# The work area of SBUF moved by 128 bytes against the weights

## The chip, the cores and the metric

The kernel runs on one core of a Trainium2 chip. The metric is the time of one execution on the device in microseconds (us). A second number, the span, runs from the first to the last instruction in the profile of one execution.

## The reference, cut to what matters

Three layers follow each other: a decaying linear attention, a feed-forward layer with an ELU, and a feed-forward layer with a softmax-gated activation and a layer norm.

```python
for t in range(S):                      # B, H, S, D = 4, 8, 768, 64
    state = gamma * state + k_t v_t^T
    y_t = scale * q_t state
x = y as (3072 tokens, 512)
h = x @ w_in                            # 512 x 2048
g = where(h > 0, h, exp(min(h, 0)) - 1)
x = g @ w_out                           # 2048 x 512
h = x @ w_in2                           # 512 x 1024
solu = h * softmax(h)
ln = (solu - mean) / sqrt(var + 1e-6) * g_ln
out = ln @ w_out2                       # 1024 x 512
```

## The kernel before

The kernel has three stages, and every engine runs its own instruction list, in an order that is written out by hand; semaphores join them.

**Attention.** The 3072 tokens are cut into 48 units: 4 batches, 6 chunks of 128 tokens, 2 groups of four heads. SP loads one unit (512 KB, 4096 bytes in each of 128 partitions) into one of four slots of `tiles`. The load of a slot waits for `unit_done` of the unit that used it last. TensorE makes the scores (`scores`, L366), then, in `attend`, the part from the state (L384, moving operand `qd`, stationary operand `state`), the part within the chunk (L390) and the new state (L398). These are plain float32 products.

**First feed-forward layer** (`ffn_block`). Six blocks of 512 tokens. For each of 16 slices `f` of 128 hidden columns, `up` makes h in 12 matmuls and `down` adds to the output in 12. A float32 product is made out of three products of the type float32r: the high part of the activations with the high and with the low part of the weights, and the low part of the activations with the high part of the weights. So a slice is 24 matmuls of 512 moving columns, each with its own load of 128x128 weights: L431, L432, L437 in `up` and L451, L452, L455 in `down`. Here the activations (`x_hi`, `x_lo`, `g_hi`, `g_lo`) are the moving operand and the weights (`w_hi`, `w_lo`) the stationary one. ScalarE and VectorE make the ELU and the high and low parts of a slice while TensorE is at others.

**Second feed-forward layer** (`tile_step`). 24 tiles of 128 tokens. `norm_transposes` is 8 transposes (L497, the operands are `ident` and `e3`), `solu_up` is 2 x 12 matmuls (L481 to L483) with the activations `x2_hi`, `x2_lo` stationary and the weights moving, `solu_down` is 24 matmuls (L510 to L512) with `n_hi`, `n_lo` stationary and the weights moving. For tile 0 `solu_up` takes `first_hi` and `first_lo` in place of `x2_hi` and `x2_lo`.

**Where things lie.** In each partition of SBUF the regions follow each other from byte 16512: the constants (640 bytes; `ident` is their first), `xT`, the region of `w_hi` (65,536 bytes), the region of `w_lo` (the same) and last the work area. All of them but the constants begin at a multiple of 256. The work area holds `tiles`, `qd`, `A`, the masks, `state`, `state_d` in the first stage, `x_hi`, `x_lo`, `e`, `g_hi`, `g_lo` in the second, and `x2_hi`, `x2_lo`, `e3` in the third, with `stats` and its like behind them. `first_hi`, `first_lo`, `n_hi` and `n_lo` lie in the region of `w_hi`, over weights that are no longer needed, and `y_sb` in that of `w_lo`. Every tile of weights begins at a multiple of 512 from its region's start, every moving operand of 512 columns at a multiple of 2048 from that of its own.

Of the kernel before, what the change touches and what calls it, by code (L numbers as in the profile page):

```python
# [47 lines left out]
def build(nc, units, w1, w_in2, w_out2, g_ln, tables, out):  # L48
# [4 lines left out]
    with ctx:  # L53
# [3 lines left out]
        def region(nbytes):  # L57
            at = top[0]
            top[0] += nbytes
            return at  # L60

        def place(name, cols, dt, at):
            return nc.alloc_sbuf_tensor_at(name, [P, cols], dt, offset=at)
# [2 lines left out]
        XT_AT = region(KD * TOK * 4)  # L66
        WHI_AT = region(NW1 * 512 * 4)
        WLO_AT = region(NW1 * 512 * 4)
        WORK_AT = region(0)
        assert WORK_AT % 256 == 0  # L70


        xT = place("xT", KD * TOK, f32, XT_AT)[:, :].rearrange("p (k t) -> p k t", k=KD)
# [13 lines left out]

        stats = place("stats", 12, f32, WORK_AT + 28672)
        bn = place("bn", 12, f32, WORK_AT + 28736)
        mv = place("mv", 2, f32, WORK_AT + 28800)  # L90


        at = WORK_AT
        tiles = place("tiles", TILE_SLOTS * UT, f32, at)[:, :].rearrange("p (s c) -> p s c", s=TILE_SLOTS)
# [18 lines left out]

        at = WORK_AT
        x_hi = place("x_hi", KD * TB, f32r, at)[:, :].rearrange("p (k t) -> p k t", k=KD)
# [846 lines left out]
```

How the kernel before makes its waits and increments, by code:

```python
        @block.sync  # L215
# [5 lines left out]
                sp.dma_start(w_raw[:, f, :], w1[:, f, :]).then_inc(w_raw_in[f], 16)  # L221
                sp.dma_start(w_raw[:, NF1 + f, :], w1[:, NF1 + f, :]).then_inc(w_raw_in[f], 16)
            def load_early_chunk(n):
                f, part = n // 2, n % 2 * NF1
                sp.dma_start(w_raw[:, part + f, :], w1[:, part + f, :]).then_inc(w_raw_in[f], 16)
            sp.dma_start(tiles[:, 0, 0:2 * PG * C], units[0, 0, :, 0:2 * PG * C]).then_inc(first_qk_in, 16)
            sp.dma_start(tiles[:, 0, 2 * PG * C:UT], units[0, 0, :, 2 * PG * C:UT]).then_inc(tile_in[0], 16)
            sp.wait_ge(first_qk_in, 16)
            load_tile(0, 1)
            for i in range(2, TILE_SLOTS):
                sp.wait_ge(tile_in[i - 2], 16)
# [4 lines left out]
            def sequence(b, last):  # L239
                for i in range(UNITS):
                    if i + TILE_SLOTS < UNITS or not last:
                        sp.wait_ge(unit_done, 1 + b * UNITS + i + 1)
                        load_tile(b + (i + TILE_SLOTS) // UNITS, (i + TILE_SLOTS) % UNITS)
                    if last and i < 2 * EARLY:
                        load_early_chunk(i)
# [3 lines left out]
            sequence(B - 1, True)  # L250
            for f in range(EARLY, NF1):
                load_weights(f)
            sp.wait_ge(h_done, (NB - 1) * NF1 + W4)
            for k in range(KD):
                sp.dma_start(w_raw[:, W3 + 2 * k:W3 + 2 * k + 2, :],
```

## Time and profile before

| | |
|---|---|
| time, median of 3 runs | 926.67 us (924.86 to 928.87) |
| time of the profiled execution | 926.35 us |
| its span | 924.5 us |
| TensorE busy, share of the span | 98% |
| VectorE, ScalarE, GpSimd busy | 45%, 37%, 12% |
| mean granted clock of TensorE | 0.998 |

Matmuls are pipelined and their ends are modelled, so the busy time of TensorE says only that it had work. The time that one matmul costs is read from the distance between two starts.

### The profile page before, as it was taken

The page shows a single profiled execution, that of the slowest core. Times are in us where ns is not written, and L with a number is a line of the kernel's source. Part 1 is how long each engine was busy: PE and PEld are TensorE (multiplying, and loading weights), DVE is VectorE, ACT ScalarE, POOL GpSimd, SP SyncE. Part 2 cuts the span into 40 slices and gives each one's busy share as a digit, 9 for nine tenths or more (in the row PEclk, how much of TensorE's full clock was granted, in tenths as well). Part 3 has the DMA queues.
Part 4 walks back from the last instruction along what each step waited for, and adds up shares of the span by engine and source line. Part 5 has one row for each costly group of instructions (what it writes and reads, how often), then busy time and mean ns, then how long its engine had stood idle before and what let it go on. Part 6 is the DMA issues. An engine that isn't in the chain of part 4 may idle for free.

```text
span 924.5 us, 13461 instructions
## 1 busy us (share of the span) xinstructions
PE 907.8 (98%) x4910; PEld 751.0 (81%) x4910; DVE 416.9 (45%) x826; ACT 346.0 (37%) x625; POOL 112.4 (12%) x147
## 2 busy tenths in 40 slices
PE   8999899999999999999999999999999999999998
PEld 5777788888888888888888888888888888888887
DVE  3555754433224222422332233246766665566663
ACT  2443665544334333433443344345222222222222
POOL 3555400000000000000000000014111111111110
PEclk9999999999999999999999999999999999999999
DMA  7777950000000000000000000310000000000000
GB/s 240 230 243 245 314 224 1 1 0 1 1 1 0 0 0 0 0 0 0 0 0 0 0 1 0 114 46 23 12 23 23 23 23 23 23 23 23 23 23 35
DMA packets 17818, 45.26 MB, mean 49 GB/s; under 512 B 2304, under 2 KB 2432, under 8 KB 17792
## 3 DMA queue, kind: packets, MB, share of 16 engines
q1 hardware_dynamic: 17072, 44.12, 13.9%
q10 hardware_dynamic: 720, 0.79, 0.3%
q8 instruction: 17, 0.28, 0.1%
q14 instruction: 9, 0.07, 0.0%
HBM read 38.61 MB, written 6.29 MB: 49 GB/s over the span
## 4 chain that ended last, share of the span: by engine, by line
PE 90%; DMA 7%; issue 1%; DVE 1%; ACT 0%; POOL 0%; SPq 0%; DVEq 0%; POOLq 0%; ACTq 0%
PE ps L431 9%; PE ps L452 9%; PE ps L432 9%; PE ps L437 9%; PE ps L451 9%; PE ps L455 9%; DMA tiles<-units_dram 6%; PE ps L510 5%; PE ps L512 5%; PE ps L511 5%; PE ps L482 4%; PE ps L481 4%; PE ps L483 4%; PE ps L497 2%; PE ps L366 2%; PE ps L390 2%
## 5 line engine op out<-in xcount | busy, mean ns | idle before, releaser
L634 DVE SCALAR_TENSOR_TENSOR e<-e,ps 128x512 f32<-128x512 f32 x96 | 66.0, 687 | 210.0 <-ACT e L810 210.0
L431 PE MATMUL ps<-x_hi,w_hi 128*128 128x512 f32 x384 | 149.5, 389 | 0.0
L432 PE MATMUL ps<-x_hi,w_lo 128*128 128x512 f32 x384 | 149.4, 389 | 0.0
L451 PE MATMUL ps<-g_hi,w_hi 128*128 128x512 f32 x384 | 149.4, 389 | 0.0
L452 PE MATMUL ps<-g_hi,w_lo 128*128 128x512 f32 x384 | 149.4, 389 | 0.0
L455 PE MATMUL ps<-g_lo,w_hi 128*128 128x512 f32 x384 | 149.4, 389 | 0.0
L639 DVE TENSOR_TENSOR g_lo<-e,g_hi 128x512 fp32r<-128x512 f32 x96 | 68.4, 712 | 121.7 <-ACT g_hi L816 121.5
L808 ACT ACTIVATE e<-ps 128x512 f32<-128x512 f32 x96 | 57.3, 597 | 157.5 <-PE ps L437 156.8
L816 ACT ACTIVATE g_hi<-e 128x512 fp32r<-128x512 f32 x96 | 60.7, 632 | 129.1 <-PE ps L455 119.6
L437 PE MATMUL ps<-x_lo,w_hi 128*128 128x512 f32 x384 | 102.6, 389 | 0.0
L431 PEld LDWEIGHTS ps<-x_hi,w_hi 128*128 128x128 f32 x384 | 72.1, 188 | 15.1 <-issue 0.2
L452 PEld LDWEIGHTS ps<-g_hi,w_lo 128*128 128x128 f32 x384 | 72.1, 188 | 15.0
L437 PEld LDWEIGHTS ps<-x_lo,w_hi 128*128 128x128 f32 x384 | 72.1, 188 | 14.9
L432 PEld LDWEIGHTS ps<-x_hi,w_lo 128*128 128x128 f32 x384 | 72.1, 188 | 14.9
L455 PEld LDWEIGHTS ps<-g_lo,w_hi 128*128 128x128 f32 x384 | 72.1, 188 | 14.9
L451 PEld LDWEIGHTS ps<-g_hi,w_hi 128*128 128x128 f32 x384 | 72.0, 188 | 15.0
L510 PE MATMUL ps<-w_hi,n_hi 128*128 128x512 f32 x192 | 75.0, 390 | 0.4 <-DVE n_lo L676 0.4
L512 PE MATMUL ps<-w_hi,n_lo 128*128 128x512 f32 x192 | 74.8, 390 | 0.0
L511 PE MATMUL ps<-w_lo,n_hi 128*128 128x512 f32 x192 | 74.7, 389 | 0.0
L481 PE MATMUL ps<-w_hi,x_hi 128*128 128x512 f32 x184 | 73.5, 399 | 0.0
L482 PE MATMUL ps<-w_lo,x_hi 128*128 128x512 f32 x184 | 71.7, 390 | 0.0
L483 PE MATMUL ps<-w_hi,x_lo 128*128 128x512 f32 x184 | 71.7, 390 | 0.0
(73 smaller groups left out, 1124.0 us busy)
## 6 DMA issues: line engine op xcount, KB each, us to landing
tiles<-units_dram SPq DMA_DIRECT2D x47, 512.0 KB, 4.2
w_raw<-w_dram SPq DMA_DIRECT2D x32, 256.0 KB, 6.1
out_dram<-y_sb SPq DMA_DIRECT2D x24, 256.0 KB, 2.0
w_raw<-w_in_dram SPq DMA_DIRECT2D x4, 512.0 KB, 5.0
w_raw<-w_out_dram SPq DMA_DIRECT2D x4, 512.0 KB, 3.3
mask_and_q_decay<-tables_dram ACTq DMA_DIRECT2D x3, 256.0 KB, 4.8
tiles<-units_dram SPq DMA_DIRECT2D x2, 256.0 KB, 3.2
ident<-tables_dram SPq DMA_DIRECT2D x1, 64.0 KB, 5.1
```

Of the source, the lines that this page charges most:

```text
L431: nc.tensor.matmul(bank, hi, x_hi[:, k, :], start=(k == 0), stop=False)
L432: nc.tensor.matmul(bank, lo, x_hi[:, k, :], start=False, stop=False)
L437: last = nc.tensor.matmul(bank, hi, x_lo[:, k, :], start=False, stop=(k == KD - 1))
L451: nc.tensor.matmul(ps[:, 4 + m, :], hi, g_hi[:, f % 2, :], start=(f == 0), stop=False)
L452: nc.tensor.matmul(ps[:, 4 + m, :], lo, g_hi[:, f % 2, :], start=False, stop=False)
L455: last = nc.tensor.matmul(ps[:, 4 + m, :], hi, g_lo[:, f % 2, :], start=False, stop=(f == NF1 - 1))
L481: nc.tensor.matmul(bank, x_h[:, k, :], hi, start=(k == 0), stop=False)
L482: nc.tensor.matmul(bank, x_h[:, k, :], lo, start=False, stop=False)
L483: last = nc.tensor.matmul(bank, x_l[:, k, :], hi, start=False, stop=(k == KD - 1))
L510: nc.tensor.matmul(bank, n_hi[:, par, f, :], hi, start=(f == 0), stop=False)
L511: nc.tensor.matmul(bank, n_hi[:, par, f, :], lo, start=False, stop=False)
L512: last = nc.tensor.matmul(bank, n_lo[:, par, f, :], hi, start=False, stop=(f == NF2 - 1))
```

## The change

The work area begins 128 bytes later. Its address is then 128 modulo 256, and that of the weights stays at 0 modulo 256. All tiles of the work area move by the same 128 bytes, and no instruction is added, removed or reordered.

```diff
@@ -66,8 +66,8 @@
         XT_AT = region(KD * TOK * 4)
         WHI_AT = region(NW1 * 512 * 4)
         WLO_AT = region(NW1 * 512 * 4)
-        WORK_AT = region(0)
-        assert WORK_AT % 256 == 0
+        WORK_AT = region(128) + 128
+        assert WORK_AT % 256 == 128 and WHI_AT % 256 == 0
```

## Rows read from the trace of the kernel before

**Rows 1.** The page: busy share and instructions, busy and clock in 40 slices.

```profile
PE 907.8 (98%) x4910; PEld 751.0 (81%) x4910; DVE 416.9 (45%) x826; ACT 346.0 (37%) x625; POOL 112.4 (12%) x147
...
PE   8999899999999999999999999999999999999998
...
PEclk9999999999999999999999999999999999999999
```

**Rows 2.** The page: the chain that ended last, shares by engine.

```profile
PE 90%; DMA 7%; issue 1%; DVE 1%; ACT 0%; POOL 0%; SPq 0%; DVEq 0%; POOLq 0%; ACTq 0%
```

**Rows 3.** The chain's pieces (start us, length us, what): `up` of two slices.

```profile
128.40 0.91 PE ps L437 x4
...
623.44 0.91 PE ps L437 x4
```

**Rows 4.** Windows, TensorE only: length, busy (count), clock, DMA share, GB/s.

```profile
128.38:623.43 495.05, 495.05 (x2186) 1.00 0.02 8
```

**Rows 5.** Groups by line and form: busy us, mean ns, idle before.

```profile
L431 PE MATMUL ps<-x_hi,w_hi 128*128 128x512 f32 x384 | 149.5, 389 | 0.0
...
L510 PE MATMUL ps<-w_hi,n_hi 128*128 128x512 f32 x192 | 75.0, 390 | 0.4 <-DVE n_lo L676 0.4
...
L481 PE MATMUL ps<-w_hi,x_hi 128*128 128x512 f32 x184 | 73.5, 399 | 0.0
...
L497 PE MATMUL ps<-ident,e 128*128 128x128 f32 x192 | 24.8, 272 | 0.0
```

**Rows 6.** Timeline of TensorE's weight loads (start us, length us): one in `up`.

```profile
399.79 0.19 PEld L432 LDWEIGHTS ps<-x_hi,w_lo 128*128 128x128 f32 x1
```

**Rows 7.** Timeline of TensorE's matmuls: the one that runs then.

```profile
399.78 0.39 PE L431 MATMUL ps<-x_hi,w_hi 128*128 128x512 f32 x1
```

**Rows 8.** The bfloat16 warm-up: its durations (min/median/max ns), and its last two matmuls.

```profile
L404 PE MATMUL ps<-warm x14: 379/634/634, 1.3 to 6.5; 128*128 128x512 bf16 x14
...
6.24 0.59 PE L404 MATMUL ps<-warm 128*128 128x512 bf16 x2
```

**Rows 9.** Timeline of matmuls: the start of the first feed-forward layer.

```profile
115.74 0.39 PE L432 MATMUL ps<-x_hi,w_lo 128*128 128x512 f32 x1
...
116.90 0.39 PE L431 MATMUL ps<-x_hi,w_hi 128*128 128x512 f32 x1
```

**Rows 10.** State products (durations; three on the timeline), and eight transposes on the timeline.

```profile
L384 PE MATMUL ps<-qd,state x160: 275/275/580, 13.7 to 114.6; 128*128 128x128 f32 x160
...
21.74 0.50 PE L384 MATMUL ps<-qd,state 128*128 128x128 f32 x3
...
684.69 1.03 PE L497 MATMUL ps<-ident,e 128*128 128x128 f32 x8
```

**Rows 11.** The chain's pieces in the attention: loads of units.

```profile
by line: PE ps L431 9.4%; PE ps L452 9.4%; PE ps L432 9.4%; PE ps L437 9.4%; PE ps L451 9.4%; PE ps L455 9.4%; DMA tiles<-units_dram 6.3%; PE ps L510 4.5%; PE ps L512 4.5%; PE ps L511 4.5%; PE ps L482 4.3%; PE ps L481 4.3%; PE ps L483 4.3%;
...
23.24 4.52 DMA tiles<-units_dram
30.17 3.90 DMA tiles<-units_dram
```

**Rows 12.** Groups on ScalarE and VectorE in one stretch of `ffn_block`.

```profile
L816 ACT ACTIVATE g_hi<-e 128x512 fp32r<-128x512 f32 x65 | 41.1, 632 | 92.6 <-PE ps L455 86.5 <-DVE e L634 6.0
L810 ACT ACTIVATE e<-e 128x512 f32<-128x512 f32 x65 | 41.1, 632 | 2.1
L808 ACT ACTIVATE e<-ps 128x512 f32<-128x512 f32 x64 | 38.3, 598 | 112.2 <-PE ps L437 111.6
...
L634 DVE SCALAR_TENSOR_TENSOR e<-e,ps 128x512 f32<-128x512 f32 x65 | 44.7, 687 | 153.3 <-ACT e L810 153.3
L639 DVE TENSOR_TENSOR g_lo<-e,g_hi 128x512 fp32r<-128x512 f32 x64 | 44.3, 692 | 87.4 <-ACT g_hi L816 87.4
```

**Rows 13.** Windows of the second layer, all engines: busy (count), clock, DMA.

```profile
700.00:900.00 200.00, 200.00 (x954) 167.12 (x953) 120.89 (x272) 55.53 (x101) 30.25 (x34) 1.00 0.06 22
```

## The prediction

> **What bounds the kernel.** I read the page first: TensorE has work in 98% of the span at the full clock from end to end [rows 1], and the chain of work that ended last lies 90% on TensorE and 7% on DMA [rows 2]. The busy share does not say whether a matmul could be cheaper, so the next thing to read is the distance between starts. In the chain, the last four matmuls of `up` (L437 x4) stand at 128.40 us and, 91 slices of 24 matmuls later, at 623.44 us [rows 3]: 495.04 us for 2184 matmuls, 226.67 ns each, and TensorE is never without work in that stretch [rows 4]. The number is the same over the whole stretch; what ScalarE, VectorE or the DMA queues do in it leaves no mark. 512 columns at 2.4 GHz, the higher of the clock's two levels, are 213.3 ns. So each matmul costs 13.3 ns more than its columns. The last two matmuls of the bfloat16 warm-up, of 512 columns too, lie much closer: together 0.59 us, less one matmul's 0.379 us, leaves about 216 ns between starts [rows 8] (426.67 ns would be the lower clock, so this pair ran at the upper one). The feed-forward matmuls pay about 10.7 ns more than that pair.
>
> **Where the 10.7 ns could be.** The load of the next weights begins with the matmul that runs: the load for L432 at 399.79 us, under the matmul of L431 that started at 399.78 us [rows 6, 7]. So all through the matmul two streams read SBUF: 2048 bytes of the moving operand in a partition, and 512 bytes of weights. In the warm-up they read bfloat16, half the bytes. A second thing in the trace says that the two disturb each other: at the start of the first layer there are five distances from 115.74 to 116.90 us, 232 ns each on average [rows 9], with the same operands; after that they fall into 227 ns and stay. Nothing but the relative timing of loads and matmuls differs. So the surcharge depends on how the two streams lie to each other, and is 13 ns in the settled state and 19 ns off it. Whether it depends on the addresses the trace can't show: all 2304 matmuls of the first layer have both operands at 0 modulo 256.
>
> One pair of operands does differ by 128 today: `ident` is at 128 modulo 256 and `e3` at 0. Eight transposes of 128 columns take 1.03 us; less the length of one, 0.272, this is 0.758 for seven distances, 108 ns each [rows 5, 10], against 2 x 53.3 = 106.7 ns for two passes of 128 columns. Three state products with both operands at 0 take 0.50 us; less the length of one, 0.275, this is 0.225 for two distances, 112 ns each at the same number of columns and passes [rows 10]. The pair of unlike addresses has the smaller surcharge, 2 against 5 ns. It is weak evidence, since the two are different kinds of product.
>
> **The change part by part.** No instruction is added. Four things could move.
>
> (a) The matmuls whose two operands now lie 128 apart: six lines like L431 with 384 each [rows 5], 2304, and L481 to L483 with 184 each, 552; together 2856. The price of one has to be bounded from both sides: below, by the columns alone, 213.3 ns, which is -13.3 ns each or -38.1 us; above, by the worst average that the trace shows for this form, 232 ns [rows 9], +5.3 ns or +15.1 us. The nearest row for two streams that don't meet is the warm-up pair, 216 ns [rows 8]: -10.7 ns, -30.5 us. Nothing excludes zero. I take -10.7 ns, for these reasons: the surcharge exists, it depends on how the streams lie to each other, both streams start together at the same address modulo 256 today, and the one pair that starts half of 256 apart has almost none.
>
> (b) The matmuls that don't change their relation: L510 to L512 (both operands in the weights' regions), 576, the 24 with `first_hi` and `first_lo`, and all products of the attention, whose two operands are both in the work area and both move. Nothing. These are the control within the kernel: L510 to L512 must stay at 227 ns.
>
> (c) The transposes, whose two operands become alike: 192 by at most 112 - 108 = 4 ns, 0 to +0.8 us. I take +0.6.
>
> (d) The loads of the units, whose destination is now at 128 modulo 256. They are 6.3% of the chain, 58 us, or some 14 loads of about 4.2 us [rows 11]. The nearest rows for a load that goes better or worse are loads of the chain, from 3.90 to 4.52 us [rows 11]; half of this spread on 14 loads is 4 us either way, and as there is no row that speaks of addresses, I take nothing.
>
> The Trainium skill, "DMA: Bandwidth & Descriptors", section "How a descriptor splits into AXI transactions", says that a descriptor that doesn't start at a multiple of 256 bytes is cut at the boundaries and pays for an extra piece; for a read of 4096 bytes this is one more in 16. By that page the estimate for 58 us of loads is +3.6 us, if it holds for writes too; no row of this trace bears on it.
>
> What the gain on TensorE meets: a slice falls from 5.44 to 5.18 us. ScalarE needs 0.598 + 0.632 + 0.632 = 1.86 us for it and VectorE 0.687 + 0.692 = 1.38 us [rows 12], so they stay hidden; in the first block the splits of the weights add two more operations of such a size on each and still fit. In the second layer VectorE is busy 120.9 of 200 us [rows 13]; its share would go from 60 to 62%. At the change of layers VectorE, ScalarE and GpSimd convert the next weights, and TensorE waits once for `n_lo` (L510) [rows 5]; a shorter last block could lengthen such waits. I take +0.5 us.
>
> **Sum.** Against the profiled execution's own 926.35 us (span 924.5 us, 1.85 us around it), which is 0.3 below the median of 926.67: 926.35 - 30.5 + 0.6 + 0.5 = 897.0 us.
>
> **The rivals.** *The addresses don't matter (no change).* The surcharge is then one of time or of the type alone: float32r weights take more to load or to hand over. For it: the surcharge is exact and steady at 226.67 ns, and after each disturbance it returns to the same value [rows 3, 9], so a shift of 128 bytes may only move the streams to another place from which they settle in the same state. Against it: the first distances of the layer. Time: 926.35 + 0.6, so 924 to 930 us.
>
> The Trainium skill, "TensorE: Matmul & The Clock Gate", section "Step-by-step: what each phase is for", says that TensorE has two independent read ports to SBUF and that loading the next weights takes no bandwidth from the matmul. By that rule this rival is right and the time stays at 927 us. The trace does not agree with it fully: matmuls of one form lie 227 and 232 ns apart while weights are being loaded.
>
> *The streams meet more often (slower).* The settled state of today is the lowest that the trace shows for this form, and the disturbed ones are all worse [rows 9]. If the shift puts the streams into such a relation for good, each of the 2856 matmuls costs 232 ns: +5.3 x 2856 = +15.1 us, with (c) 942 us. It decides as soon as the settled distance is over 228.3 ns, which is +0.5% of the kernel. For it: a shift in address of 128 bytes is 32 of the 512 columns, 13 ns, a larger shift than those of 1 or 2 ns that already cost 5 ns. Against it: the transposes.
>
> *Half of it (faster, but less).* The two streams run at different rates, so their places drift, and unlike beginnings avoid only part of the meetings: 221 ns, -16 us, 911 us.
>
> **How the numbers follow.** Full gain 0.28 (897 us), half gain 0.14 (911 us), no change 0.27 (927 us), slower 0.31 (942 us, or more). The likeliest side is faster, with 0.42 split over two cases, and its own range is 890 to 918 us. A measurement of this kernel tells 0.5%, 4.6 us, from no change. Faster 0.42, same 0.27, slower 0.31. The range has to hold cases of both signs: from 890 us, the 213.3 ns bound less a little, to 944 us, the slower case with the loads' cost of (d). What is left out is mostly a slower state beyond what the trace shows.
>
> **What would show it.** L437 in the chain: slices 5.18 us apart in place of 5.44. The same 216 ns for L481 to L483, and 227 ns unchanged for L510 to L512. If L510 moves too, the cause isn't the relation of the addresses. The transposes: a length of eight of 1.05 us in place of 1.03. The chain's loads of units: 4.2 us; over 4.5 us would show (d). The prediction is wrong if the slices stay at 5.44 us (the streams settle alike, or never depended on the address), and wrong in sign if they go over 5.48 us.

## The result: slower by 1.8%

| | before | changed |
|---|---|---|
| median | 926.67 us (924.16 to 928.87, 5 runs) | 942.51 us (940.49 to 948.01, 5 runs) |
| ratio, 95% interval | | 1.0178 [1.0148, 1.0207] |
| profiled execution | 926.35 us | 948.01 us (span 946.2) |

The profiled execution of the changed kernel is the longest of its five, 5.5 us over their median. The page has the same shape as before [rows 1, 2]: TensorE has work in 98% of the span, the chain lies on it.

```profile
PE 926.7 (98%) x4910; PEld 755.9 (80%) x4910; DVE 418.9 (44%) x826; ACT 346.1 (37%) x625; POOL 112.0 (12%) x147
...
PE 91%; DMA 7%; issue 1%; DVE 1%; ACT 0%; POOL 0%; SPq 0%; DVEq 0%; POOLq 0%; ACTq 0%
```

So the spacing of matmuls has to say it. From the chain's pieces of the changed kernel (start us, length us), the counterpart of [rows 3]:

```profile
134.21 0.92 PE ps L437 x4
...
647.30 0.94 PE ps L437 x4
```

and the window between them, TensorE only (length, busy, clock, DMA share, GB/s), the counterpart of [rows 4]:

```profile
134.19:647.28 513.09, 513.09 (x2210) 1.00 0.02 7
```

513.09 us for 92 slices of 24 matmuls are 232.4 ns each, against 226.67. The window shows TensorE with work throughout and the clock full: each matmul has become dearer by 5.7 ns. The timeline of the changed kernel shows that the spacing is no longer a constant:

```profile
399.88 0.39 PE L431 MATMUL ps<-x_hi,w_hi 128*128 128x512 f32 x1
400.11 0.40 PE L432 MATMUL ps<-x_hi,w_lo 128*128 128x512 f32 x1
400.35 0.40 PE L431 MATMUL ps<-x_hi,w_hi 128*128 128x512 f32 x1
400.59 0.40 PE L432 MATMUL ps<-x_hi,w_lo 128*128 128x512 f32 x1
400.82 0.39 PE L431 MATMUL ps<-x_hi,w_hi 128*128 128x512 f32 x1
```

0.23 and 0.24 us mix. In this stretch the distances run between 227 and 242 ns and never settle; before, they were 226 or 227 ns for 495 us on end. Where both operands lie in the weights' regions (L510 to L512), the distance is again 227 ns once a group has run for a while (changed kernel):

```profile
690.15 0.39 PE L512 MATMUL ps<-w_hi,n_lo 128*128 128x512 f32 x1
690.38 0.39 PE L510 MATMUL ps<-w_hi,n_hi 128*128 128x512 f32 x1
690.60 0.39 PE L511 MATMUL ps<-w_lo,n_hi 128*128 128x512 f32 x1
690.83 0.39 PE L512 MATMUL ps<-w_hi,n_lo 128*128 128x512 f32 x1
```

The first distances of such a group do change. The 24 matmuls of L510 to L512 for a tile follow those of L481 to L483, which lie at unlike places now. In the group that starts at 698.20 us these distances are 236, 224, 231, 236, 229, 231 and 231 ns before the 227 ns come back; its first three matmuls are

```profile
698.20 0.40 PE L510 MATMUL ps<-w_hi,n_hi 128*128 128x512 f32 x1
698.43 0.39 PE L511 MATMUL ps<-w_lo,n_hi 128*128 128x512 f32 x1
698.66 0.39 PE L512 MATMUL ps<-w_hi,n_lo 128*128 128x512 f32 x1
```

In most groups it is so by turns: seven distances off 227 ns in one, about one in the next. In the kernel before, the median group holds 227 ns from its first distance on. The 23 distances of a group take 5238 ns on average against 5220, so this adds some 0.4 us over the 24 tiles.

The time between the first and the last start of one line gives the loss by layer. The view of one line gives the durations (min/median/max, ns) and the first and the last start (us). For the kernel before it gives L431 from 115.4 to 628.3, which is 512.9 us, and L481 (the 184 with `x2_hi`) from 643.2 to 902.3, 259.1 us. For the changed kernel:

```profile
L431 PE MATMUL ps<-x_hi,w_hi x384: 389/393/506, 120.9 to 646.7; 128*128 128x512 f32 x192
L481 PE MATMUL ps<-w_hi,x_hi x184: 390/394/480, 661.9 to 923.9; 128*128 128x512 f32 x184
```

525.8 us, +12.9, in the first feed-forward layer, and 262.0 us, +2.9, in the second. Together they are 15.8 us (the second number contains the 0.4 us of L510 to L512); the medians differ by 15.84 us. Most of the rest of the profiled execution's excess lies before 120.9 us, in the attention (the first layer began at 115.4 us before); the runs below test whether it belongs to the change.

### The profile page after: what moved, and what is told of

The parts are those of the page before. It is cut to its first block, busy times and chain, and to the rows that moved or that the text cites. A ratio compares the mean times of both kernels' runs of the same rounds, so it can differ in the third digit from the quotient of the medians.

```text
span 946.2 us, 13461 instructions
## 1 busy us (share of the span) xinstructions
PE 926.7 (98%) x4910; PEld 755.9 (80%) x4910; DVE 418.9 (44%) x826; ACT 346.1 (37%) x625; POOL 112.0 (12%) x147
## 4 chain that ended last, share of the span: by engine, by line
PE 91%; DMA 7%; issue 1%; DVE 1%; ACT 0%; POOL 0%; SPq 0%; DVEq 0%; POOLq 0%; ACTq 0%
PE ps L431 9%; PE ps L432 9%; PE ps L455 9%; PE ps L452 9%; PE ps L437 9%; PE ps L451 9%; DMA tiles<-units_dram 6%; PE ps L510 4%; PE ps L512 4%; PE ps L511 4%; PE ps L483 4%; PE ps L481 4%; PE ps L482 4%; PE ps L497 2%; PE ps L366 2%; PE ps L390 2%
## 5 line engine op out<-in xcount | busy, mean ns | idle before, releaser
L431 PE MATMUL ps<-x_hi,w_hi 128*128 128x512 f32 x384 | 151.7, 395 | 0.0
L432 PE MATMUL ps<-x_hi,w_lo 128*128 128x512 f32 x384 | 151.7, 395 | 0.0
L455 PE MATMUL ps<-g_lo,w_hi 128*128 128x512 f32 x384 | 151.7, 395 | 0.0
L452 PE MATMUL ps<-g_hi,w_lo 128*128 128x512 f32 x384 | 151.6, 395 | 0.0
L451 PE MATMUL ps<-g_hi,w_hi 128*128 128x512 f32 x384 | 151.6, 395 | 0.0
L437 PE MATMUL ps<-x_lo,w_hi 128*128 128x512 f32 x384 | 104.8, 395 | 0.0
L431 PEld LDWEIGHTS ps<-x_hi,w_hi 128*128 128x128 f32 x384 | 72.4, 189 | 16.9 <-issue 0.2
L510 PE MATMUL ps<-w_hi,n_hi 128*128 128x512 f32 x192 | 75.3, 392 | 0.1
L512 PE MATMUL ps<-w_hi,n_lo 128*128 128x512 f32 x192 | 75.0, 391 | 0.0
L481 PE MATMUL ps<-w_hi,x_hi 128*128 128x512 f32 x184 | 74.5, 405 | 0.0
L483 PE MATMUL ps<-w_hi,x_lo 128*128 128x512 f32 x184 | 72.7, 395 | 0.0
```

The lines of the kernel that those rows point to most:

```text
L431: nc.tensor.matmul(bank, hi, x_hi[:, k, :], start=(k == 0), stop=False)
L432: nc.tensor.matmul(bank, lo, x_hi[:, k, :], start=False, stop=False)
L437: last = nc.tensor.matmul(bank, hi, x_lo[:, k, :], start=False, stop=(k == KD - 1))
L451: nc.tensor.matmul(ps[:, 4 + m, :], hi, g_hi[:, f % 2, :], start=(f == 0), stop=False)
L452: nc.tensor.matmul(ps[:, 4 + m, :], lo, g_hi[:, f % 2, :], start=False, stop=False)
L455: last = nc.tensor.matmul(ps[:, 4 + m, :], hi, g_lo[:, f % 2, :], start=False, stop=(f == NF1 - 1))
```

## The experiments

Theory R: what counts is where the running matmul's moving operand lies against the weights, modulo 256. Theory A: what counts is the moving operand's own address. Theory D: the loads of the units that land at 128 modulo 256, or something else in the attention, take part.

**e1_all_shifted: everything 128 bytes later, the relation unchanged.**

```diff
-        top = [16512]
+        top = [16640]
```

> Every region begins 128 bytes later than in the kernel before, the weights and xT too; weights and work area are both at 128 modulo 256, so that their relation is that of before. Theory R (what counts is where the moving operand lies against the stationary one): slices of the first layer 5.44 us apart, 927 us. Theory A (what counts is that the moving operand does not begin at a multiple of 256, whatever the weights do): slices 5.58 us as in the changed kernel, and L510 to L512 slower too, 945 us or more. The landing of units at 128 modulo 256 (theory D) would show as a longer attention alone.

928.81 us, ratio to the kernel before 1.0005 [0.9986, 1.0024].

```profile
L431 PE MATMUL ps<-x_hi,w_hi x384: 389/389/504, 114.4 to 627.3; 128*128 128x512 f32 x192
```

512.9 us, to the tenth what the kernel before has. The moving operands of the first layer begin at 128 modulo 256 here as they do in the changed kernel, and nothing is lost. Theory A falls.

**e2_x2_back: the changed kernel, but with the second layer's tiles at multiples of 256.**

```diff
-        x2_hi = place("x2_hi", 2 * KD * P, f32r, WORK_AT)...
-        x2_lo = place("x2_lo", 2 * KD * P, f32r, WORK_AT + 4096)...
-        e3 = place("e3", 2 * F2, f32, WORK_AT + 8192)...
+        x2_hi = place("x2_hi", 2 * KD * P, f32r, WORK_AT + 128)...
+        x2_lo = place("x2_lo", 2 * KD * P, f32r, WORK_AT + 128 + 4096)...
+        e3 = place("e3", 2 * F2, f32, WORK_AT + 128 + 8192)...
```

> The changed kernel with x2_hi, x2_lo and e3 of the second layer 128 bytes later still, at a multiple of 256 as the weights. Theory R: L481 to L483 fall back to 227 ns, 552 x 5.7 ns = 3.1 us less than the changed kernel, 939.4 us; the first layer keeps 232 ns. If the stationary operand's place did not matter, no change: 942.5 us.

943.87 us (4 runs), ratio 1.0164 [1.0119, 1.0209]. The median is 4.5 us above what was expected, and the interval is too wide to tell. The profile tells: both layers are as expected.

```profile
L431 PE MATMUL ps<-x_hi,w_hi x384: 390/393/505, 120.3 to 646.1; 128*128 128x512 f32 x192
...
L481 PE MATMUL ps<-w_hi,x_hi x184: 389/389/478, 661.3 to 920.3; 128*128 128x512 f32 x184
```

525.8 us as in the changed kernel, and 259.0 us as in the kernel before. Part of the excess in this execution is again ahead of the first layer, which began at 120.3 us.

**e3_only_x2: the kernel before, with only the second layer's tiles 128 bytes later.** The same three lines as in e2, each with `+ 128`, made in the kernel before.

> The kernel before with only x2_hi, x2_lo and e3 of the second layer 128 bytes later; the first layer, the attention and the landing of the units are as before. Theory R: L481 to L483 at 232.4 ns, 552 x 5.7 = +3.1 us, about 931; the transposes, whose operands become alike, at 108 to 112 ns, at most +0.8 us. If the cost of the changed kernel had another source (landing of the units, the first layer's waits), nothing: 927.5 us.

930.19 us, ratio 1.0027 [1.0009, 1.0045], +2.8 us.

```profile
L431 PE MATMUL ps<-x_hi,w_hi x384: 389/389/499, 116.5 to 629.3; 128*128 128x512 f32 x192
...
L481 PE MATMUL ps<-w_hi,x_hi x184: 390/394/478, 644.3 to 906.3; 128*128 128x512 f32 x184
```

512.8 and 262.0 us: in the second layer it is the stationary operand that has moved, and the distance is the same 232 ns. So the stationary operand's place counts as much as the moving one's at a shift of 128. The transposes, whose two operands are alike here, keep 109 ns; so the change adds nothing there.

**e4_work_64: the work area 64 bytes later instead.**

```diff
-        WORK_AT = region(0)
+        WORK_AT = region(64) + 64
```

> The work area 64 bytes later than in the kernel before, in place of 128. By the spacings of the groups in m1_places_f32r: first layer (weights 0, moving 64) 228.9 ns, +2.2 x 2304 = +5.1 us; second layer (stationary 64, moving 0) 233.3 ns, +6.7 x 552 = +3.7 us; 927.5 + 8.8 = 936 us. If only the distance of 128 did harm, 927.5 us.

937.76 us, ratio 1.0127 [1.0102, 1.0152].

```profile
L431 PE MATMUL ps<-x_hi,w_hi x384: 388/392/496, 115.1 to 633.0; 128*128 128x512 f32 x192
...
L481 PE MATMUL ps<-w_hi,x_hi x184: 392/398/481, 648.0 to 910.5; 128*128 128x512 f32 x184
```

517.9 us (+5.0) and 262.5 us (+3.4), close to what the spacings of the bare groups below had said (+5.1 and +3.7). So 128 is not special: 64 costs too, and more where it is the stationary operand that has moved. The median is 10.4 us above the kernel before, 2 us more than the two layers hold; that rest is not explained.

**e5_only_attention: the changed kernel, with the tiles of both feed-forward layers back at multiples of 256.**

```diff
-        at = WORK_AT
+        at = WORK_AT - 128
...
-        x2_hi = place("x2_hi", 2 * KD * P, f32r, WORK_AT)...
+        x2_hi = place("x2_hi", 2 * KD * P, f32r, WORK_AT - 128)...
```

`at` is where `x_hi`, `x_lo`, `e`, `g_hi` and `g_lo` are placed; `x2_lo` and `e3` are moved as `x2_hi` is.

> The changed kernel with the tiles of both feed-forward layers 128 bytes earlier, at multiples of 256; only what the attention uses in the work area (units, qd, A, masks, state) lies at 128 modulo 256, away from its constants, xT and the weights. Theory R alone: the slices are 5.44 us apart, L481 to L483 at 227 ns, and 927.5 us. In the profiles of two kernels with the work area at 128 and the weights at 0 the first layer began at 120.9 and 120.3 us, against 114.4 to 116.5 us in four others; if that comes from the place of the attention's tiles, it begins at 119 us or more here and the kernel takes some 932 us; if it is a spread from run to run, 114 to 117 us.

926.48 us, ratio 1.0006 [0.9987, 1.0026].

```profile
L431 PE MATMUL ps<-x_hi,w_hi x384: 387/389/497, 112.2 to 625.1; 128*128 128x512 f32 x192
```

The first layer began at 112.2 us, earlier than in any other profile. The units' landing at 128 modulo 256 and the attention cost nothing that can be measured.

**e6_changed_again: the changed kernel once more.**

> The changed kernel once more, beside the one with only the attention moved, on the same chip. By the spacings, 2304 x 5.7 + 552 x 5.7 = +16.3 us over the kernel before, 943 to 944 us. If the late beginning of the first layer in its first profile (120.9 us) belongs to the change, it is there again and the ratio to the kernel with only the attention moved stays at 16.3 us while both lie higher than the kernel before; if it was a spread, the first layer begins at 114 to 117 us.

942.26 us, ratio 1.0165 [1.0137, 1.0193].

```profile
L431 PE MATMUL ps<-x_hi,w_hi x384: 390/393/497, 113.7 to 639.5; 128*128 128x512 f32 x192
...
L481 PE MATMUL ps<-w_hi,x_hi x184: 390/394/478, 654.7 to 916.8; 128*128 128x512 f32 x184
```

525.8 and 262.1 us once more, but this time the first layer began at 113.7 us. The late beginning in the first profile was a spread of the attention from run to run, and theory D falls. The loss belongs to the two feed-forward layers.

The granted clock marks the late profiles. In the stretch from 60 to 80 us it was 0.91 in the first profile of the changed kernel and in that of e2_x2_back, and 1.00 in the six others; these two are the ones whose first layer began after 120 us. The rows are those of the first profile and of this one, TensorE only:

```profile
60.00:80.00 20.00, 16.71 (x202) 0.91 0.66 205
...
60.00:80.00 20.00, 18.57 (x248) 1.00 0.73 240
```

Whether the lower clock delayed the attention or came of a delay is not shown.

**Matmuls by themselves.** Five kernels hold only groups of 120 matmuls, each with its load of weights, 16 tiles of weights and 4 moving operands in turn; nothing of the reference is computed. Cut to what matters, the loop is

```python
for i in range(120):
    w = ws[...][:, (i % 16) * 128:(i % 16) * 128 + 128]   # at the offset of the weights
    x = xs[n][:, (i % 4) * 512:(i % 4) * 512 + 512]       # at the offset of the moving operand
    nc.tensor.matmul(ps[0:128, (i // 12) % 8, 0:512], w, x,
                     start=(i % 12 == 0), stop=(i % 12 == 11))
```

The numbers in the tables are ns between starts, the mean over the last 100 of a group; the rows shown give first and last start of a group, which lie 119 distances apart. Each kernel ran once.

> Only matmuls of float32r, 128x128 weights and 512 moving columns, back to back with a load each, in 16 groups of 120; nothing of the reference is computed. Places modulo 256 of (weights, moving): (0, 0), (0, 32), ... (0, 224), (0, 256), then (128, 128), (128, 0), (64, 64), (64, 0), (64, 192), (0, 0), (0, 128). Theory R: the spacing depends on the difference alone: 226.7 ns for (0, 0), (0, 256), (128, 128), (64, 64); 232 ns for (0, 128), (128, 0), (64, 192). Between these, unknown; if only exactly alike places settle, all others are 230 to 233 ns. Theory A: (128, 128) and (64, 64) are as slow as (0, 128) and (0, 64), and (128, 0) is 226.7 ns.

| weights, moving (bytes, modulo 256) | ns |
|---|---|
| (0, 0) twice, (0, 256), (64, 64), (128, 128) | 226.67 in each |
| (0, 64) | 228.9 |
| (64, 192) | 232.4 |
| (0, 32), (0, 96), (0, 128) twice, (0, 192), (0, 224), (128, 0), (64, 0) | 233.3 or 233.4 in each |
| (0, 160) | 234.3 |

Rows of (0, 128), (0, 256), (128, 128), (128, 0), (64, 64) and (64, 0), in this order:

```profile
L71 PE MATMUL ps<-xe,wa x120: 392/394/398, 152.1 to 179.9; 128*128 128x512 f32 x120
...
L71 PE MATMUL ps<-xi,wa x120: 389/389/397, 264.2 to 291.2; 128*128 128x512 f32 x120
L71 PE MATMUL ps<-xj,wb x120: 389/389/393, 291.5 to 318.4; 128*128 128x512 f32 x120
...
L71 PE MATMUL ps<-xk,wb x120: 387/394/398, 318.7 to 346.4; 128*128 128x512 f32 x120
...
L71 PE MATMUL ps<-xl,wc x120: 387/389/397, 346.7 to 373.7; 128*128 128x512 f32 x120
...
L71 PE MATMUL ps<-xm,wc x120: 394/394/394, 373.9 to 401.7; 128*128 128x512 f32 x120
```

27.7 or 27.8 us for 119 distances at unlike places, 26.9 or 27.0 at like ones. Only TensorE works in these groups, so the effect needs neither ScalarE nor VectorE nor a transfer. The tile of (0, 256) begins at a multiple of 256 as that of (0, 0) does; among the groups at like places the two operands lie 0 bytes apart modulo 512 in (64, 64) and 256 in the others, and all have the same distance, so 256 is period enough.

Theory R holds for like places: at 512 columns they have the least distance wherever they lie. That the difference alone counts holds nearly: (128, 0) has the 233.3 ns of (0, 128), (64, 0) that of (0, 192), but (64, 192), 128 apart too, has 232.4 ns.

> The same with bfloat16 operands in 14 groups of 120: (0, 0), (0, 32), ... (0, 256), (128, 128), (128, 0), (64, 64), (0, 128), (0, 0). If the two streams meet because of the bytes that they read, half the bytes leave less to meet: 216 ns in each group. If the effect belongs to the address alone, (0, 128) is some 5 ns above (0, 0) here too.

215.8 ns in all 14 groups. Some records of matmuls are missing here, so two groups are taken by their first starts: 51.8 us from (0, 32) to (0, 96), and again to (0, 160), for 240 matmuls each.

```profile
L71 PE MATMUL ps<-xb,wa x118: 379/379/379, 64.8 to 90.5; 128*128 128x512 bf16 x118
...
L71 PE MATMUL ps<-xd,wa x118: 379/379/379, 116.6 to 142.3; 128*128 128x512 bf16 x118
...
L71 PE MATMUL ps<-xf,wa x118: 379/379/379, 168.4 to 194.1; 128*128 128x512 bf16 x118
```

With bfloat16 no place makes a difference. The Trainium skill, "TensorE: Matmul & The Clock Gate", section "Step-by-step: what each phase is for", says that the load of weights reads through a port of its own and takes nothing from the running matmul. The bfloat16 groups agree. With float32r the distance depends on where the weights lie against the moving operand, 226.7 or 233.3 ns; no run here shows whether the load takes read bandwidth there, or something else makes the difference.

> Only matmuls of float32r again, 16 groups of 120. (weights, moving, moving columns, columns of weights): (0,0,512,128), then the moving operand at 4, 8, 16, 24 and 64, then the weights at 16, 32, 96 and 160, then 64 and 32 columns of weights with the moving operand at 0 and at 128, then 256 moving columns with 128 of weights at 0 and at 128. If the surcharge of 13.3 ns at like places is what the load of weights takes from the moving stream, it falls with the columns of weights: half of 10.7 over the bfloat16 spacing of 215.8, 221 ns at 64 columns and 218.5 at 32, and the difference between 0 and 128 halves too. If it is a fixed cost of the type, 226.7 ns stays at all sizes of the load, and 120 ns at 256 moving columns. A place that beats 226.7 ns would be new.

| 512 moving, 128 columns of weights | ns | columns moving, of weights | at 0 | at 128 |
|---|---|---|---|---|
| (0, 0), (16, 0) | 226.67 | 512, 64 | 229.9 | 229.3 |
| (0, 64) | 228.9 | 512, 32 | 231.7 | 230.7 |
| (0, 16) | 231.7 | 256, 128 | 120.0 | 118.7 |
| (0, 8), (0, 24), (32, 0), (160, 0) | 233.3 or 233.4 | | | |
| (96, 0); (0, 4) | 234.3; 236.7 | | | |

Rows of the loads and the matmuls with 32 columns of weights:

```profile
L67 PEld LDWEIGHTS ps<-xm,w x120: 107/108/112, 374.5 to 402.0; 128*32 128x32 f32 x120
L67 PE MATMUL ps<-xm,w x120: 388/392/398, 374.7 to 402.2; 128*32 128x512 f32 x120
```

The load falls from 188 to 108 ns and the spacing rises from 226.7 to 231.7 ns. The surcharge does not shrink with the load: both expected cases fall, the one in proportion to the load (221 and 218.5 ns) and the one of a fixed 226.7 ns. At 256 moving columns the expected 120 ns came out.

> Only float32r matmuls, 16 groups of 120. 448, 384, 320, 256, 192 and 480 moving columns with 128 of weights, each with the moving operand at 0 and at 128; then 512 moving columns with 96 and with 112 columns of weights, at 0 and at 128. Theory F (the surcharge is one amount per matmul, paid where one stream follows the other): 13.3 ns over the columns at every count for places alike, so 200, 173.3, 146.7, 120, 93.3 and 213.3 ns. Theory M (the load takes from the moving stream in proportion to what they overlap): with fewer moving columns the load overlaps all of them and the surcharge stays, but 96 and 112 columns of weights fall below 226.7 ns by 2.7 and 1.3 ns. If the settled state is special to 128 and 512 columns, other counts show no difference between 0 and 128 in one direction.

| columns moving, of weights | at 0 | at 128 |
|---|---|---|
| 480, 128 | 216.7 | 213.3 |
| 448, 128 | 202.7 | 204.0 |
| 384, 128 | 173.3 | 176.0 |
| 320, 128 | 146.7 | 146.7 |
| 256, 128 | 120.0 | 118.7 |
| 192, 128 | 111.7 | 111.7 |
| 512, 112 | 228.9 | 231.7 |
| 512, 96 | 230.0 | 231.7 |

Rows with 480 moving columns, at 0 and at 128:

```profile
L68 PE MATMUL ps<-xk,w x120: 374/382/401, 222.5 to 248.3; 128*128 128x480 f32 x120
...
L68 PE MATMUL ps<-xl,w x120: 373/376/382, 248.5 to 273.9; 128*128 128x480 f32 x120
```

Neither theory F nor theory M holds as it was put; 112 and 96 columns of weights are dearer than 128 and not cheaper. At 384, 320 and 256 columns and like places the surcharge is 13.3 ns, as theory F says, but at 480 it is 16.7, at 448 16.0 and at 192 31.7 ns (80 ns are the columns). And like places are not the better ones in general: at 480 and 256 columns, 128 is faster, at 384 and 448 slower, at 320 and 192 equal. Of the third case of the expectation this came out: what 0 and 128 do at 512 columns says nothing of other counts.

> Only float32r matmuls with 512 moving columns and 128 of weights, 16 groups of 120: the weights at 4, 8, 12, 20, 24 and 28 with the moving operand at 0; the moving operand at 40, 48, 56, 72 and 80 with the weights at 0; then, each in every second matmul only, the moving operand at 128, the weights at 128, both at 128, the weights at 16, the moving operand at 64. Theory R for each pair of a running matmul and the load beside it: with only one of two matmuls at 128, each running matmul meets like and unlike places in turn, so about 230 ns, and the alternation of both the same, since the load beside a matmul is that of the next one. If only a whole sequence of like places settles, 232 to 234 ns for all of these. A place under 226.7 ns would be a faster layout for the kernel.

230.0 to 236.7 ns in all 16 groups: the weights at 4, 8, 12, 20, 24 and 28 gave 232.4, 230.7, 230.0, 233.3, 231.1 and 235.0; the moving operand at 40, 48, 56, 72 and 80 gave 233.3, 233.3, 232.5, 233.4 and 231.1. With the shift in every second matmul only, 128 on the moving operand gave 230.0, 128 on the weights 232.2, 128 on both 236.7, 16 on the weights 230.0 and 64 on the moving operand 231.0. The row of both at 128 in turn:

```profile
L68 PE MATMUL ps<-xn,w x120: 397/397/398, 403.8 to 432.0; 128*128 128x512 f32 x120
```

The 230 ns expected for the first of these came out, those for the weights and for both did not. When both alternate, each load lies unlike the matmul beside it, so theory R for each pair would give 233.3 ns; the 236.7 ns measured, the most of any group, are not explained by pairs. 16 bytes on the weights cost nothing as a constant and 3.3 ns as an alternation. No place among those tried was under 226.67 ns for this shape, so none gives a faster version.

## Why the prediction was wrong

**The step that failed** is (a), the price of one matmul whose operands lie 128 apart. The prediction took it that unlike places free the matmul of its surcharge, -10.7 ns or -30.5 us; the runs show that they add to it, +5.7 ns by the mean distance of the first layer, on 2856 matmuls, and +15.8 us in the two layers together. Everything else hangs on it. Three arguments carried it, and each fell.

- *The nearest row for two streams that don't meet is the warm-up pair at 216 ns* [rows 8]. That pair is bfloat16 and the matmuls are float32r. m2 has 215.8 ns for bfloat16 at all places tried, and no float32r group at 512 columns came under 226.67 ns, so the row belongs to the type and could say nothing about places.
- *The pair of unlike addresses (the transposes) has the smaller surcharge* [rows 10]. With both operands alike, in e3 and in the changed kernel, eight transposes still take 1.03 us:

```profile
691.75 1.03 PE L497 MATMUL ps<-ident,e 128*128 128x128 f32 x8
```

  Their distance stays at 109 ns, so the difference from the state products was one of the kind of product, as the text had allowed. The term (c) of +0.6 us is nothing.
- *The surcharge of 13.3 ns is made by the two streams meeting, so apart they would be free of it.* At 128 apart, with nothing else running, it is 20.0 ns (m1). With a quarter of the weights to load it is larger, not smaller (m3).

**What was right.** The rival *the streams meet more often*, with a chance of 0.31, gave the sign, the price and the time: 232 ns from the disturbed start of the first layer [rows 9], against 232.4 measured; 942 us against 942.5. The sign came from an argument, that the settled state was the lowest known. That the size agrees so well is in part luck: nothing shows that the disturbance after a change of layers and the one by places are the same, and the bare groups of this shape at unlike places lie from 228.9 to 236.7 ns. That the two streams collide, as the rival's name says, was only argued and is not shown. The upper bound of +5.3 ns was passed by 0.4 ns. The measured time lies in the stated range of 890 to 944 us, but this range had been made to hold cases of both signs. (b) held but for the 0.4 us at the beginnings of L510 to L512; once settled they keep 227 ns, and the state products of the attention keep 112 ns. That the relation counts and not the address was foreseen and is shown by e1. The argument against this rival was the transposes; without it the row at hand of the right type off the settled state pointed to slower.

**(d)**, nothing for the landing of the units: right, by the ratios of e1 (1.0005) and e5 (1.0006), whose units land at 128 modulo 256 too. The Trainium skill, "DMA: Bandwidth & Descriptors", section "How a descriptor splits into AXI transactions", led to an estimate of +3.6 us if its rule held for writes too; e5, with an interval from -1.2 to +2.4 us around the kernel before, does not bear that out.

**The waits.** The gain's own +0.5 us never came into question, as there was no gain. ScalarE and VectorE stay hidden in the first layer: TensorE has work in all of the 513.09 us of the window above.

**What stays open** is what the surcharge is. In the settled state the spacing is 226.67 ns, 544 cycles at the clock's upper level of 2.4 GHz, with no deviation over a whole stretch; at 128 apart it goes through values from 227 to 242 ns (in the kernel), or by turns 229 or 230 and 237 or 238 ns (in m1). That the settled state depends on both places, on both counts of columns and on the operands of successive matmuls is shown. Why, these runs don't say.

## What to carry to other kernels

For float32r matmuls that follow each other without a gap, read the distance between starts: a place in SBUF was worth 2.5% of each of them here, and no busy share, wait or chain names it. Keep a layout whose distances were measured as settled, and after any change in the layout look whether the distances are still one number; test the shape in question by itself, since at 480 or 256 columns the better place is the other one. A row of another type is no bound for this one: of two rows, the one of the same form in a worse state weighs more than the one of another form in a better state.

## What the runs showed of the hardware

- float32r, 128x128 weights, 512 columns: 226.67 ns at like places modulo 256, 228.9 to 236.7 ns at the others that were tried, but for one (the weights 16 bytes later, 226.67). bfloat16: 215.8 ns at all places tried, in steps of 32 bytes.
- The effect is not symmetrical: 64 bytes on the moving operand give 228.9 ns, on the weights 233.3.
- Fewer columns of weights make float32r matmuls of 512 columns dearer: 226.7, 228.9, 230.0, 229.9 and 231.7 ns at 128, 112, 96, 64 and 32 columns, at like places.
- At 192 moving columns a matmul still costs 111.7 ns, of which the columns are 80; there 0 and 128 make no difference.
- A group at like places that follows one at unlike places takes one to seven distances to settle (the changed kernel's L510 to L512 after L481 to L483).
